# A gated scan and two feed-forward layers on one core: plain products in the first tile, the weights of layer 2 taken over in 14 slots, and an earlier drain of the third output bank

### What does this kernel compute?

```python
sig = 1.0 / (1.0 + np.exp(-f_logit))
f = lower_bound + (1.0 - lower_bound) * sig
for t in range(S):                       # S = 6080, B = 2, D = 256
    h = f[:, t] * h + (1.0 - f[:, t]) * x[:, t]
    y[:, t] = h
x = y.reshape(B * S, D)                  # 12160 x 256
h = x @ w_in1;  g = h - np.tanh(h);            x = g @ w_out1
h = x @ w_in2;  g = np.maximum(0.01 * h, h);   out = g @ w_out2
```

### Which lines change?

The first tile of layer 1 computes its 2x2 blocks by 8 plain products (each 3 matmuls), each block in a PSUM bank of its own, with no sums of inputs and no additions of partial banks. Its weights are the plain ones; W21, which the 7-product scheme never uses by itself, lies for this tile in parts of x_hi and x_lo that are free then. The weight sums of layer 1 are still made by GpSimd in this tile, rounded and subtracted in the slot behind, and first used in tile 1. The scan of the first tile goes through both halves of sequence A before those of sequence B, the first weight load is issued one place earlier, and 50 warming matmuls at the start and 8 in slot 0 stand in place of 60. The 8 weight groups of layer 2 are rounded and split in slots 1 to 14 of the 16 slots of tiles 11 and 12 (w_in in slots 1, 3, 5, 7, 8, 10, 11, 13, w_out in 2, 4, 6, 8, 9, 11, 12, 14), where before both were done in each of slots 1 to 9 (w_in in 1 to 8, w_out in 2 to 9). In every tile, ScalarE copies the third output bank out (drain(s - 1, 1, 0)) near the end of slot 0, where before it did so at the start of slot 1. The loads and stores of the queue are reordered to match. The remaining edits, not shown, are the counts of the semaphores, shifted by the products that tile 0 no longer has.

```diff
-WARM = 60
+WARM = 50
...
+FIRST_ORDER = (0, 2, 1, 3)
+X12 = T4
+FIRST_DONE = {C11: 1, C21: 2, C22: 3, C12: 4}
+FILL = 8
...
+    WI_SLOT = (1, 3, 5, 7, 8, 10, 11, 13)
+    WO_SLOT = (2, 4, 6, 8, 9, 11, 12, 14)
+
+    def taken_over(s, g, slots):
+        if not isinstance(s, int) or s not in (LAST, SWITCH):
+            return None
+        at = 8 * (s - LAST) + g
+        return slots.index(at) if at in slots else None
+
+    def w21_place(buf, g):
+        return buf[:, T3 if g < 4 else T1, g % 4 * P:(g % 4 + 1) * P]
+
+
...
             def load_wi(n):
                 g = n % GROUPS
-                if n >= 2:
-                    sp.wait_ge(wi_ready, n - 1)
+                if n >= GROUPS + 2:
+                    sp.wait_ge(wi_ready, n - GROUPS - 1)
+                elif n >= 2:
+                    sp.wait_ge(sum_w_ready, n - 1)
...
             first_unit(0)
             first_unit(1)
+            load_wi(0)
             first_unit(2)
-            load_wi(0)
             first_unit(3)
...
-            for n in range(10, 16):
+            for n in (10, 11, 12):
                 load_wi(n)
                 load_wo(n)
+            load_wi(13)
             store(LAST, 1, 0)
             store(LAST, 1, 1)
+            sp.wait_ge(y_stored, 32 * LAST)
+            load_raw(SWITCH + 1)
+            load_wo(13)
+            for n in (14, 15):
+                load_wi(n)
+                load_wo(n)
             sp.wait_ge(y_stored, 32 * TILES)
-            load_raw(SWITCH + 1)
...
+            def plain_bank(c):
+                return {C11: p_ps[:, :W_FIRST], C22: q_ps[:, :W_FIRST], C21: x_ps[:, 0, :W_FIRST], C12: x_ps[:, 1, :W_FIRST]}[c]
+
+            def plain_block(g, c):
+                f, b = BLOCK_OF[c]
+                bank = plain_bank(c)
+                if g >= 1:
+                    pe.wait_ge(full_ready, 4 * (g - 1) + c + 1)
+                if f == 0:
+                    weights = [(wi_hi[:, g, W11, :], wi_lo[:, g, W11, :]), (wi_hi[:, g, W12, :], wi_lo[:, g, W12, :])]
+                else:
+                    weights = [(w21_place(x_hi, g), w21_place(x_lo, g)), (wi_hi[:, g, W22, :], wi_lo[:, g, W22, :])]
+                inputs = (X11, X21) if b == 0 else (X12, X22)
+                for k in range(2):
+                    hi, lo = weights[k]
+                    i = inputs[k]
+                    nc.tensor.matmul(bank, hi, x_hi[:, i, :W_FIRST], start=k == 0, stop=False)
+                    nc.tensor.matmul(bank, hi, x_lo[:, i, :W_FIRST], start=False, stop=False)
+                    mm = nc.tensor.matmul(bank, lo, x_hi[:, i, :W_FIRST], start=False, stop=k == 1)
+                mm.then_inc(plain_done, 1)
+
+            def warm(count):
+                for _ in range(count):
+                    nc.tensor.matmul(y_ps[:, 1, 1, :], zeros[:, :P], zeros[:, :], start=True, stop=True)
+
+            def plain_slot(g):
+                pe.wait_ge(plain_w_ready, g + 1)
+                if g == 0:
+                    pe.wait_ge(x_ready, 2)
+                    plain_block(g, C11)
+                    plain_block(g, C21)
+                    warm(FILL)
+                    pe.wait_ge(x_ready, 4)
+                    plain_block(g, C22)
+                    plain_block(g, C12)
+                else:
+                    for c in (C11, C22, C21, C12):
+                        plain_block(g, c)
+                        outputs(0, g - 1, c, 0, W_FIRST)
+                        outputs(0, g - 1, c, 1, W_FIRST)
 
...
-            def first_wi_round():
-                act.wait_ge(wi_in[0], 16)
-                nc.scalar.copy(wi_hi[:, 0, W22:S1, :], wi_stage[:, 0, 1:4, :]).then_inc(first_wi_hi_ready, 1)
-
-            def first_wi_sums_round():
-                act.wait_ge(sums_w_ready, 1)
-                nc.scalar.copy(wi_hi[:, 0, S1:, :], wi_stage[:, 0, 4:8, :]).then_inc(wi_hi_ready, 1)
+            def plain_w_round(n):
+                act.wait_ge(wi_in[n % 2], 16 * (n // 2 + 1))
+                nc.scalar.copy(w21_place(x_hi, n), wi_stage[:, n % 2, 0, :])
+                nc.scalar.copy(wi_hi[:, n, W22:S1, :], wi_stage[:, n % 2, 1:4, :]).then_inc(plain_w_hi_ready, 1)
+
+            def sum_w_round(n):
+                act.wait_ge(sums_w_ready, n + 1)
+                nc.scalar.copy(wi_hi[:, n, S1:, :], wi_stage[:, n % 2, 4:8, :]).then_inc(sum_w_hi_ready, 1)
 
             def wi_round(n):
                 act.wait_ge(sums_w_ready, n + 1)
-                if n >= GROUPS:
-                    act.wait_ge(q_done, 2 * (8 * LAST + n - GROUPS) + 2)
+                act.wait_ge(q_done, 2 * (8 * (LAST - 1) + n - GROUPS) + 2)
                 nc.scalar.copy(wi_hi[:, n % GROUPS, :, :], wi_stage[:, n % 2, 1:8, :]).then_inc(wi_hi_ready, 1)
 
...
+            def plain_slot(g):
+                if g >= 1:
+                    round_g(0, g - 1, C12, W_FIRST)
+                    sum_w_round(g - 1)
+                plain_bend(g, C11)
+                if g == 0:
+                    plain_w_round(1)
+                if g in (1, 2, 3, 4):
+                    squash(1, g - 1)
+                    forget_gate(1, g - 1)
+                round_g(0, g, C11, W_FIRST)
+                if 1 <= g and g + 1 < GROUPS:
+                    plain_w_round(g + 1)
+                wo_round(g)
+                plain_bend(g, C22)
+                round_g(0, g, C22, W_FIRST)
+                plain_bend(g, C21)
+                if g == 7:
+                    x_round(1, X11)
+                    x_round(1, T2)
+                round_g(0, g, C21, W_FIRST)
+                if g == 7:
+                    x_round(1, X21)
+                    x_round(1, T3)
+                plain_bend(g, C12)
+
...
-                if isinstance(s, int) and s == LAST and g >= 1:
-                    wi_round(GROUPS + g - 1)
-                if isinstance(s, int) and s == SWITCH and g == 0:
-                    wi_round(2 * GROUPS - 1)
+                j = taken_over(s, g, WI_SLOT)
+                if j is not None:
+                    wi_round(GROUPS + j)
...
                     leak(s, g, W)
                 round_g(s, g, C22, W)
+                if g == 0:
+                    drain(s - 1, 1, 0)
                 round_g(s, g, C21, W)
...
             first_squash(0)
             first_squash(1)
+            first_x_round(X11, 0, 0)
+            plain_w_round(0)
             first_squash(2)
-            first_wi_round()
-            x_round(0, X11)
+            first_x_round(X21, 2, 1)
             first_squash(3)
-            first_wi_sums_round()
-            x_round(0, T2)
-            copy_chain(0, 0, 0, W_FIRST)
-            x_round(0, T3)
-            x_round(0, T1)
-            copy_chain(0, 0, 1, W_FIRST)
-            x_round(0, X21)
-            x_round(0, X22)
-            copy_chain(0, 0, 2, W_FIRST)
-            x_round(0, T4)
-
-            tile(0, 1, True)
+            first_x_round(X12, 1, 2)
+            first_x_round(X22, 3, 3)
+            for g in range(GROUPS):
+                plain_slot(g)
...
+            def make_plain_g(g, c):
+                bank = {C11: p_ps[:, :W_FIRST], C22: q_ps[:, :W_FIRST], C21: x_ps[:, 0, :W_FIRST], C12: x_ps[:, 1, :W_FIRST]}[c]
+                dve.wait_ge(bent_ready, 4 * g + c + 1)
+                nc.vector.tensor_tensor(
+                    full[:, c, :W_FIRST], bank, full[:, c, :W_FIRST], ALU.subtract
+                ).then_inc(full_ready, 1)
+
+            def plain_slot(g):
+                par = g % 2
+                if g >= 1:
+                    make_plain_g(g - 1, C12)
+                    if g in (1, 2, 3, 4):
+                        drive_term(1, g - 1)
+                    split_g(g - 1, 1 - par, C12, W_FIRST)
+                if g == 5:
+                    keep_states(1)
+                    sums13(1, 1)
+                if g == 6:
+                    sums2(1)
+                make_plain_g(g, C11)
+                if g in (1, 2, 3, 4):
+                    scan(1, g - 1)
+                if g == 6:
+                    sums4(1)
+                split_g(g, par, C11, W_FIRST)
+                make_plain_g(g, C22)
+                make_plain_g(g, C21)
+                split_g(g, par, C22, W_FIRST)
+                if g == 7:
+                    x_split(1, X11, 0)
+                    x_split(1, T2, 1)
+                split_g(g, par, C21, W_FIRST)
+                if g == 7:
+                    x_split(1, X21, 2)
+                    x_split(1, T3, 3)
+
...
+            def plain_w_split(n):
+                pool.wait_ge(plain_w_hi_ready, n + 1)
                 nc.gpsimd.tensor_tensor(
-                    wi_lo[:, 0, W22:S1, :], wi_stage[:, 0, 1:4, :], wi_hi[:, 0, W22:S1, :].bitcast(F32), ALU.subtract
-                ).then_inc(first_wi_ready, 1)
-                pool.wait_ge(wi_hi_ready, 1)
+                    w21_place(x_lo, n), wi_stage[:, n % 2, 0, :], w21_place(x_hi, n).bitcast(F32), ALU.subtract)
                 nc.gpsimd.tensor_tensor(
```

(113 more changed lines are left out.)

133 lines of the change are left out of this document (73 added, 60 removed).

### Where does the old version spend its time?

The page is one execution under the profiler, slowest core; times in us unless marked ns, Lnnn a source line. Parts: engine busy times, 40 slices in busy tenths (PEclk is TensorE's granted clock), DMA queues, the critical chain, the costliest instruction groups (busy, mean ns, idle before and its releaser), DMA issues.

```text
span 2007.9 us, 28460 instructions
## 1 busy us (share of the span) xinstructions
PE 1975.6 (98%) x8699; PEld 1626.0 (81%) x8700; DVE 1614.2 (80%) x2463; ACT 1264.3 (63%) x2217; POOL 108.5 (5%) x102
## 2 busy tenths in 40 slices
PE   8899999999999999999999999999999999999999
PEld 5678888888888888888779888888888888888887
DVE  7888888888888888888887787787777877778776
ACT  6677777877777777777665554554555545555454
POOL 5500000000000000000530000000000000000000
PEclk9999999999999999999999999999999999999999
DMA  3210101101001011011110110100101101011000
GB/s 115 69 40 22 64 32 31 52 14 59 32 30 52 30 44 42 21 63 44 42 58 1 40 43 1 42 15 27 42 0 42 42 0 42 0 42 42 0 21 21
DMA packets 38215, 71.13 MB, mean 35 GB/s; under 512 B 3360, under 2 KB 5920, under 8 KB 38176
## 3 DMA queue, kind: packets, MB, share of 16 engines
q1 hardware_dynamic: 38176, 70.66, 10.4%
HBM read 45.75 MB, written 24.90 MB: 35 GB/s over the span
## 4 chain that ended last, share of the span: by engine, by line
PE 84%; DVE 8%; ACT 3%; issue 2%; POOL 1%; DMA 1%; SPq 0%; DVEq 0%; ACTq 0%
PE y_ps L297 15%; PE y_ps L298 15%; PE y_ps L299 15%; PE x_ps L289 7%; PE x_ps L288 7%; PE x_ps L287 7%; PE q_ps L288 4%; PE q_ps L287 4%; PE q_ps L289 4%; DVE full L758 3%; PE p_ps L287 2%; PE p_ps L289 2%; PE p_ps L288 2%; ACT full L532 2%; DVE g_lo L775 2%
## 5 line engine op out<-in xcount | busy, mean ns | idle before, releaser
L539 ACT CAST g_hi<-full 128x512 fp32r<-128x512 f32 (+1 forms) x768 | 472.7, 616 | 272.7 <-DVE full L758 137.6
L775 DVE TENSOR_TENSOR g_lo<-full,g_hi 128x512 fp32r<-128x512 f32 (+1 forms) x768 | 513.1, 689 | 141.9 <-ACT g_hi L539 136.8
L297 PE MATMUL y_ps<-g_hi,wo_hi 128*128 128x512 f32 (+1 forms) x1536 | 598.5, 390 | 15.5 <-DVE g_lo L775 9.6
L299 PE MATMUL y_ps<-g_hi,wo_lo 128*128 128x512 f32 (+1 forms) x1536 | 595.5, 388 | 0.0
L298 PE MATMUL y_ps<-g_lo,wo_hi 128*128 128x512 f32 (+1 forms) x1536 | 595.5, 388 | 0.0
L504 ACT COPY part<-x_ps 128x512 f32<-128x512 f32 (+1 forms) x576 | 331.5, 576 | 239.6 <-PE x_ps L289 234.2
L297 PEld LDWEIGHTS y_ps<-g_hi,wo_hi 128*128 128x128 f32 x1536 | 288.7, 188 | 84.1 <-DVE g_lo L775 15.5
L299 PEld LDWEIGHTS y_ps<-g_hi,wo_lo 128*128 128x128 f32 x1536 | 288.7, 188 | 57.2
L298 PEld LDWEIGHTS y_ps<-g_lo,wo_hi 128*128 128x128 f32 x1536 | 288.8, 188 | 56.5
L287 PE MATMUL x_ps<-x_hi,wi_hi 128*128 128x512 f32 (+1 forms) x768 | 299.1, 389 | 5.4 <-DVE x_lo L725 3.7
L288 PE MATMUL x_ps<-x_lo,wi_hi 128*128 128x512 f32 (+1 forms) x768 | 297.7, 388 | 0.0
(11 more groups left out here) (55 smaller groups left out, 1731.1 us busy)
## 6 DMA issues: line engine op xcount, KB each, us to landing
gate<-f_logit SPq DMA_DIRECT2D x44, 256.0 KB, 2.7
drive<-x SPq DMA_DIRECT2D x44, 256.0 KB, 2.9
y<-y_out SPq DMA_DIRECT2D x22, 512.0 KB, 2.8
raw<-y SPq DMA_DIRECT2D x22, 512.0 KB, 4.3
out<-y_out SPq DMA_DIRECT2D x21, 512.0 KB, 2.8
wi_stage<-w_in SPq DMA_DIRECT2D x16, 256.0 KB, 3.7
wo_stage<-w_out SPq DMA_DIRECT2D x16, 256.0 KB, 3.0
y_out<-f_logit SPq DMA_DIRECT2D x4, 224.0 KB, 3.8
```

What stands on the lines that cost most here:

```text
L297: nc.tensor.matmul(bank, hi, g_hi[:, g % 2, c, :W], start=start, stop=False, skip_group_check=True)
L299: return nc.tensor.matmul(bank, lo, g_hi[:, g % 2, c, :W], start=False, stop=stop, skip_group_check=True)
L539: nc.scalar.copy(g_hi[:, g % 2, c, :W], full[:, c, :W]).then_inc(g_hi_ready, 1)
L775: nc.vector.tensor_tensor(g_lo[:, par, c, :W], full[:, c, :W], g_hi[:, par, c, :W].bitcast(F32), ALU.subtract).then_inc(g_split, 1)
```

### How long did it take before?

| what | value |
|---|---|
| time, median of 3 runs | 2009.64 us (2007.34 to 2010.16) |
| the profiled execution: time, span | 2009.86 us, 2007.9 us |
| mean granted TensorE clock | 0.998 of full |
| TensorE busy | 1975.6 us (98%), 8699 matmuls |
| VectorE busy | 1614.2 us (80%) |
| ScalarE busy | 1264.3 us (63%) |
| GpSimd busy | 108.5 us (5%), 102 instructions |
| chain that ended last | TensorE 84%, VectorE 8%, ScalarE 3% |
| start of the first product of tile 0 | 16.29 us |
| DMA issue to landing, median | 3.7 us (wi_stage), 3.0 us (wo_stage) |

### What happened to the run time?

Faster: a run takes 0.74% less time than it did.

The changed kernel takes 1994.41 us (median; 1993.8 to 1994.7) against 2009.2 us before (the median with one more execution than the table of before has), a ratio of 0.9926 with a 95% interval of 0.9913 to 0.9939: 14.8 us or 0.74% faster.

The account below looks back on a forecast made before the run. TensorE was taken to set the pace except in the first tile (cycle of the weights) and the change of layer (VectorE slowed by GpSimd). About 1.5 us plus 6 us, the drain nothing to 1 us: 7.5 us less, 2002 us, range 1995 to 2010.

Parts of the forecast that it names:

- the size of the first tile: First tile of layer 1: 3 us more over seven cycles, 4 us less at the front, some less at hand-over; about 1.5 us gained.
- the change of layer: Slots 1 to 8 there lose 10 us as GpSimd slows VectorE; half the GpSimd work per slot should give back 6 us.
- the cycle of the weights: First tile: GpSimd's work, load and roundings, not matmuls, set the pace; 12.4 us before, near 12.8 us after.
- 3 us more over seven cycles: First tile: the loss expected from the weights' cycle growing from 12.4 us to near 12.8 us.
- the plain products remove the additions and copies, but not that cycle: First tile: bank additions and copies go, but the weights' serial cycle stays, near 12.8 us, hiding 24 more matmuls.
- 4 us less at the front: Start of the first tile: the first product starts at about 12.5 us instead of 16.3 us.
- The earlier drain: Third output bank copied out earlier, in every tile: worth nothing to 1 us.
- The strongest way to the other side: First tile's cycle takes 14.5 us, ScalarE blocked; tile 1 starts 12 us late; 2015 us; chance of slower 0.09.

### Why the time came out lower than predicted

The forecast was 2002 us, 7.5 us less, with a range down to 1995 us; the kernel took 1994.4 us, 14.8 us less (ratio 0.9926, 0.9913 to 0.9939). The main cause of the gain is the first tile: with plain products tile 1 starts at 101.7 us instead of 111.2 us, and with the new first tile alone the kernel took 2000.4 us against 2010.5 us before. The direction was right; what failed is the size of the first tile, forecast at 1.5 us and measured at 9.5 us. Tiles 1 to 10 gave 1.4 us more and the change of layer 5.1 us.

- **The step that failed: the price of the cycle of the weights.** The forecast let the slots of the first tile go at the pace of a serial cycle (load, round, split, sum, round, split; a split is the subtraction that makes a "lo") and gave it 7.7 us of GpSimd's work, 3.3 us of load and 1.5 us of two roundings, "near 12.8 us in all"; the terms add up to 12.5 us. Against 12.4 us before that was 3 us more over seven cycles. Measured, the cycle took some 11.5 us, and the seven slots behind slot 0 1.5 us less than before (81.2 us for 82.7). GpSimd's waits for load and roundings came out near their price (4.7 to 5.3 us for 4.8). Its 7.7 us of work were carried over from a tile in which VectorE was busy 18.4 us of 20; with VectorE at 12.3 us of 20 the same work took 6.4 to 6.8 us. With three additions on VectorE and three copies on ScalarE put back in each of these slots, GpSimd's work became 7.6 us and set the pace, an addition stood in the path as well, and the cycle was 12.4 us: the seven slots took 5.6 us more, and the kernel took 1999.6 us against 2010.5 us before. So the step "the plain products remove the additions and copies, but not that cycle" is where the reasoning failed: they do not remove it, but they shorten it.
- **The cycle is not the only pace.** A third staging buffer takes the load out of the cycle. With it tile 1 came 5.3 us earlier and the kernel took 1988.3 us, but in slots 1 to 4 it gained under 1 us: they stay at 11.2 to 11.4 us, and until 63.8 us the chain that ends last runs through tanh, the scan's gate steps, the subtraction and the rounding on ScalarE and VectorE, with no GpSimd and no load in it. The forecast had only the cycle; this second path, nearly as long, stands beside it, and VectorE's work lies on it.
- **"4 us less at the front" was half of it.** The forecast counted the start of the first product, from 16.3 to 12.5 us, and took slot 0 itself as unchanged. The start came 2.6 us earlier and not 3.8: the inputs were ready at 12.4 us, but the warming matmuls in front of it lasted until 13.7 us. And slot 0 fell from 12.3 to 6.8 us, so slot 1 starts 8.0 us earlier (28.6 to 20.5 us). Before, TensorE stood still in it for sums of the inputs (1.0, 1.1 and 1.5 us) and for the addition of a bank (2.2 us); four plain blocks need neither. The trace of the kernel before showed those waits. That an earlier front is kept was seen by undoing part of it: with the scans of the first tile in the old order slot 1 and tile 1 both moved back by 2 to 3 us in the trace, though the time (0.9922, 0.9906 to 0.9939) does not resolve it. That all 8 us are kept is inferred from this.
- **The account of the first tile** is, by starts of slots: 8.0 us from the front, 5.6 us from the work that was put back in the experiment, and 4.1 us lost (86.8 us for the seven slots with the work put back, 82.7 us before). Only part of the freed work was put back (VectorE busy 15.1 us of 20, 18.4 before), so the freed work may be worth more, and the loss with it. That the loss is the new order of the cycle, with two roundings of ScalarE in it, fits the waits in front of GpSimd's splits; it is a difference of runs and was not tried by itself.
- **Why VectorE and GpSimd slow each other** is seen in VectorE's subtraction that makes g. Before, with both inputs in SBUF, it took 1147 ns in the first tile; with one input in PSUM it took 611 ns in the same slots. The plain blocks turn all of them into the second kind (616 to 625 ns). The Trainium skill, SBUF — State Buffer, section "Who interferes with whom", says that a VectorE instruction with two SBUF inputs contends with a GpSimd instruction that reads SBUF, and that one with at most one SBUF input, outside the 2-port modes, does not; both numbers agree.
- **The change of layer** was forecast at 6 us and measured at 5.1 us: tiles 11 and 12 take 167.2 us before and 162.1 us after, and 167.15 us again with the takeover put back to slots 1 to 9. All of it lies in tile 11 (5.3 us); tile 12, which now bears more of the weights, is 0.2 us longer.
- **The earlier drain** was forecast at nothing to 1 us and was worth 2.2 us over tiles 1 to 10: with it put back they took 822.95 us instead of 820.77 us, and 5.8 us of waits of weight loads for the drain came back. Against the kernel before the gain in these tiles is 1.4 us (822.2 to 820.9 us), since the new first tile with the old drain was 0.7 to 1.0 us slower in them. In the trace of the kernel before TensorE's own waits for the drain are only 0.9 us; those of its weight loads, 5.8 us as well, showed that there was more to gain.
- **The strongest way to the other side**, a cycle of the weights of 14.5 us with ScalarE blocked on sums and load and 2015 us, did not come about: ScalarE's waits for a load in the first tile are 4.2 us in all, and the cycle was 11.5 us.

### What carries over to other kernels?

In a prologue, count the waits inside the first unit of work and not only its start: a scheme that saves an eighth of the matmuls by extra sums cost more there than it saved, since TensorE stood idle behind its sums. Count the warming matmuls as well: here they held the first product 1.3 us longer than its inputs did. When a change frees VectorE beside a serial GpSimd chain, re-price the chain's own instructions, and look at which instructions have two SBUF inputs; here one input in PSUM instead of SBUF made the subtraction 611 ns instead of 1147. A cycle over staging buffers goes through the place of each step in its engine's program: a further buffer takes out only the wait that the load itself causes, and a second path of nearly the same length caps the gain (5.3 us here for some 12 hoped for).

### What did the runs show of the hardware?

The start of TensorE's full speed moves from run to run by some 2 us. The warming matmuls (512 columns) begin 0.43 us apart and then about 0.21 us apart, the lower and the upper clock level (1.2 and 2.4 GHz), while the column of the granted clock shows 1.00 for the whole stretch. Weight loads of the changed kernel, then of the kernel with the work put back, whose warming matmuls are the same:

```profile
4.71 0.15 PEld L440 LDWEIGHTS y_ps<-zeros 128*128 128x128 bf16 x1 [0.28 <-issue]
5.07 2.90 PEld L440 LDWEIGHTS y_ps<-zeros 128*128 128x128 bf16 x14 [0.21 <-issue]
```

```profile
6.84 0.15 PEld L444 LDWEIGHTS y_ps<-zeros 128*128 128x128 bf16 x1 [0.28 <-issue]
7.19 0.75 PEld L444 LDWEIGHTS y_ps<-zeros 128*128 128x128 bf16 x4 [0.20 <-issue]
```

Since the first product stands behind 50 such matmuls, it came at 13.66 to 14.78 us in six traces with the same front (13.73 and 14.36 us in the changed kernel itself), so that single traces of this kernel differ by about 1 us from this alone. The Trainium skill, TensorE: Matmul & The Clock Gate, section "What's actually happening", says that the number of slow matmuls at the start varies from run to run; the traces agree.

VectorE slowed beside GpSimd in instructions with two SBUF inputs, but not in all of them alike: around the change of layer of the kernel before (945 to 1022 us), again by shape,

```profile
L758 DVE TENSOR_TENSOR full<-part,full 128x512 f32<-128x512 f32 x20 | 27.6, 1378 | 4.8 <-ACT full L532 4.8
...
L732 DVE TENSOR_TENSOR part<-p_ps,part 128x512 f32<-128x512 f32 x7 | 4.8, 686 | 0.3 <-PE p_ps L289 0.2
```

the first takes twice its 685 ns of a stretch without GpSimd (820 to 897 us), the second the same as ever; but the split of g (two SBUF inputs as well) took only 724 ns there against 687 ns. So two inputs in SBUF were not enough by themselves; whether it depends on which instruction falls together with one of GpSimd's was not tried.
